# Pooled attention with a mixer: two score groups of three banks, long runs in the moves, loads in ScalarE's queue

### Which function is being tuned?

```
# q, k, v: [4, 8, 1152, 64] f32;  U [576, 32], V [32, 576], w_ch1 [512, 2048], w_ch2 [2048, 512]
q_pool = q.reshape(B, H, S // 2, 2, D).mean(axis=3)          # 576 queries a head
scores = (q_pool @ k.transpose) / sqrt(D)                    # 576 x 1152
attn   = exp(scores - max(scores));  attn /= (sum(attn) + 1e-9)
x      = (attn @ v) with the heads joined: [4, 576, 512]
u      = x + (x.T @ U @ V).T                                 # mixes positions
out    = u + relu(u @ w_ch1) @ w_ch2
```

### Which lines change?

The six score banks become two groups of three, used by tiles in turn; a tile has one maximum over 128x1152, one exponential, and two `probs` buffers instead of three. TensorE's step is always: scores of the next tile, transposes of this one, then a piece of the previous pair's values, all of them in the next pair now. The output's transposes go into the bank of the values' sums. `pT` and `stage` have the block index outside the key tile, so that each DMA moves one run of memory in each partition. Loads are issued by ScalarE between its tiles. GpSimd cuts queries before keys.

```diff
-            probs = [sb(f"probs{n}", [P, S]) for n in range(3)]
-            pT = [sb(f"pT{w}", [P, NKT, 4, SLOTS[w], BLOCK]) for w in range(2)]
-            stage = [sb(f"stage{w}", [P, LATE_KTS, 4, SLOTS[w], BLOCK]) for w in range(2)]
+            probs = [sb(f"probs{n}", [P, S]) for n in range(2)]
+            pT = [sb(f"pT{w}", [P, 4, NKT, SLOTS[w], BLOCK]) for w in range(2)]
+            stage = [sb(f"stage{w}", [P, 4, LATE_KTS, SLOTS[w], BLOCK]) for w in range(2)]
...
-            ps_late = [trio[n][:, 0:2, 0:C3] for n in range(2)]
-            ps_early, ps_probs = trio[0][:, 2:3, 0:C3], trio[1][:, 2:3, 0:C3]
-            ps_turn, ps_out = solo[1], solo[0]
+            ps_scores = [trio[n][:, :, 0:C3] for n in range(2)]
+            ps_out, ps_probs, ps_halves = solo[0], solo[1][:, 0:C3], solo[1][:, C3:BANK]
...
+            VALUES_AT = {0: (0, 6, 9), 1: (0, 0, 2), 2: (0, 2, 4), 3: (0, 4, 6),
+                         4: (1, 6, 9), 5: (1, 0, 2), 6: (1, 2, 4), 7: (1, 4, 6)}
+            COPY_AT = {3: 0, 7: 1}
+            Q_LOADS_AT, TURN_AT = 3, 8
...
-                            sp.dma_start(pT[w][c * BLOCK:(c + 1) * BLOCK, 0:LATE_KTS, a, :, :]
-                                         .rearrange("p k s n -> p k (s n)"),
-                                         stage[w][a * BLOCK:(a + 1) * BLOCK, :, c, :, :]
-                                         .rearrange("p k s n -> p k (s n)")).then_inc(moved[w][p], 16)
+                            sp.dma_start(pT[w][c * BLOCK:(c + 1) * BLOCK, a, 0:LATE_KTS, :, :]
+                                         .rearrange("p k s n -> p (k s n)"),
+                                         stage[w][a * BLOCK:(a + 1) * BLOCK, c, :, :, :]
+                                         .rearrange("p k s n -> p (k s n)")).then_inc(moved[w][p], 16)
...
                         if not (last and t == MID):
-                            for c in range(3):
-                                scores(*ahead, c, begin=first and t < MID)
-                        for c in range(LATE, 3):
-                            turn_probs(i, t, c, first)
-                        if t in W0_AFTER and not first:
-                            values(m - 1 + p, 1 - p, 0, W0_AFTER[t])
...
+                            scores(*ahead, begin=first and t < MID)
+                        turn_probs(i, p, t, first)
+                        if t in VALUES_AT and not first:
+                            values(m - 1 + p, 1 - p, *VALUES_AT[t])
...
-                    nc.scalar.activation(probs[t % 3][:, LATE * C3:S].rearrange("p (c n) -> p c n", c=3 - LATE), ps_early,
-                                         ACT.Exp, bias=neg_max[:, t:t + 1], accum_out=row_sum[:, p, 0, t:t + 1]
-                                         ).then_inc(probs_early, 1)
...
+                    nc.scalar.activation(probs[(p + t) % 2][:, :].rearrange("p (c n) -> p c n", c=3), score_banks(p, t),
+                                         ACT.Exp, bias=neg_max[:, t:t + 1], accum_out=row_sum[:, p, t:t + 1]
+                                         ).then_inc(probs_done, 1)
...
                     for t in range(NQT):
                         softmax(i, p, t, first)
                         if t in COPY_AT and not first:
                             copy_out(i - 1, COPY_AT[t])
-                        for c in range(LATE, 3):
-                            copy_probs(i, t, c, first)
+                        copy_probs(i, t, first)
+                        if t == Q_LOADS_AT and more:
+                            for x in range(2):
+                                act.wait_ge(q_added[x], i + 2)
+                                load_q(x, i + 2)
+                    if not last:
+                        if not first:
+                            act.wait_ge(out_full, 2 * i)
+                        for x in range(2):
+                            load_v(x, i + 1, 1 - p)
+                    if more:
+                        for x in range(2):
+                            act.wait_ge(k_cut[x], i + 2)
+                            load_k(x, i + 2)
...
-                    nc.vector.tensor_reduce(part_max[:, t, 0:1], late_bank(p, t), XY, ALU.max).then_inc(max_part, 1)
...
+                    nc.vector.tensor_reduce(neg_max[:, t:t + 1], score_banks(p, t), XY, ALU.max, negate=True
+                                            ).then_inc(max_ready, 1)
```

More of the change, by code:

```diff
@@ L119, in pooled_attention_mixer @@
             scores_full = sem("scores_full")
-            max_part, max_ready = sem("max_part"), sem("max_ready")
-            probs_early, probs_late = sem("probs_early"), sem("probs_late")
+            max_ready = sem("max_ready")
+            probs_done = sem("probs_done")
             probs_turned = sem("probs_turned")
-            pT_done = [sem(f"pT_done{c}") for c in range(3)]
+            pT_done = sem("pT_done")
             staged, early_used = sem("staged"), sem("early_used")
@@ L144, in tiles, with score_banks @@
                 return NQT * i + t
[L146 to L152, removed]
+            def score_banks(p, t):
+                return ps_scores[(p + t) % 2]
             def half_of(t):
@@ L223, in pair @@
                     move(i, p, 0)
[L224 to L234, removed]
                 each_pair(sp, pair)
-                sp.wait_ge(out_full, 2 * PAIRS - 2)
                 move(PAIRS - 1, 1, 1)
@@ L292, in pair @@
                     else:
-                        pool.wait_ge(scores_full, 3 * tiles(i, 0))
+                        pool.wait_ge(scores_full, tiles(i, 0))
+                        pool.wait_ge(k_cut[1], i + 1)
                     for x in range(2):
+                        cut_queries(x, i + 1, 1 - p)
+                    for x in range(2):
+                        if x == 1:
+                            pool.wait_ge(k_cut[0], i + 2)
                         cut_keys(x, i + 1, 1 - p)
-                        pool.wait_ge(k_cut[x], i + 2)
-                        cut_queries(x, i + 1, 1 - p)
                 each_pair(pool, pair)
@@ L310, in _, with scores @@
             def _(pe):
-                def scores(i, p, t, c, begin=False):
+                def scores(i, p, t, begin=False):
                     n = tiles(i, t)
-                    if c == 0 and t < 2:
+                    if t < 2:
                         pe.wait_ge(k_cut[t], i + 1)
                         pe.wait_ge(q_cut[t], i + 1)
[L317 to L320, removed]
+                    if not (begin and t < 2):
+                        pe.wait_ge(probs_done, n - 1)
@@ L321, in scores @@
                     parts = [(x, at, h) for x, at in query_cols(t) for h in range(2)]
-                    for e, (x, at, h) in enumerate(parts):
-                        mm = pe.matmul(chunk_bank(p, t, c), qT[x][p][h][:, at:at + P], kT[x][p][:, c * C3:(c + 1) * C3],
-                                       start=(e == 0), stop=(e == len(parts) - 1))
+                    for c in range(3):
+                        for e, (x, at, h) in enumerate(parts):
+                            mm = pe.matmul(score_banks(p, t)[:, c, :], qT[x][p][h][:, at:at + P],
+                                           kT[x][p][:, c * C3:(c + 1) * C3],
+                                           start=(e == 0), stop=(e == len(parts) - 1))
@@ L325, in scores, with turn_probs @@
                     mm.then_inc(scores_full, 1)
-                def turn_probs(i, t, c, first):
+                def turn_probs(i, p, t, first):
                     n = tiles(i, t)
-                    pe.wait_ge(probs_early, n + 1)
+                    pe.wait_ge(probs_done, n + 1)
                     if not (first and t == 0):
-                        pe.wait_ge(pT_done[c], n)
+                        pe.wait_ge(pT_done, n)
+                    if t == 0 and not first:
+                        if not (isinstance(i, int) and i == 1):
+                            pe.wait_ge(x_ready, i - 1)
@@ L333, in turn_probs, with values @@
                     for m in range(3):
-                        kt = 3 * c + m
-                        mm = pe.transpose(ps_probs[:, c - LATE, m * P:(m + 1) * P],
-                                          probs[t % 3][:, kt * P:(kt + 1) * P], ident[:, :])
+                        kt = LATE_KTS + m
+                        mm = pe.transpose(ps_probs[:, m * P:(m + 1) * P], probs[(p + t) % 2][:, kt * P:(kt + 1) * P],
+                                          ident[:, :])
                     mm.then_inc(probs_turned, 1)
-                def values(m, p, w, piece):
+                def values(m, p, w, lo, hi):
@@ L341, in values @@
                     i = 2 * m + p
-                    lo, hi = PIECES[piece]
-                    if piece == 0:
+                    if lo == LATE_KTS:
                         for x in range(2):
                             pe.wait_ge(v_in[x][p], 16 * (m + 1))
-                        for c in range(LATE, 3):
[L347 to L351, removed]
```

(137 more changed lines are left out.)

39 lines of the change are left out of this document (7 added, 32 removed).

### Where does the old version spend its time?

The page is one execution under the profiler, slowest core; times in us unless marked ns, Lnnn a source line. Parts: engine busy times, 40 slices in busy tenths (PEclk is TensorE's granted clock), DMA queues, the critical chain, the costliest instruction groups (busy, mean ns, idle before and its releaser), DMA issues. The chain is left out here.

```text
span 938.7 us, 15391 instructions
## 1 busy us (share of the span) xinstructions
PE 875.1 (93%) x5408; PEld 715.8 (76%) x5408; DVE 486.9 (52%) x831; ACT 385.6 (41%) x911; POOL 344.0 (37%) x209
## 2 busy tenths in 40 slices
PE   4969989999989799898998999999999999999998
PEld 3646767767767577676764789998989998989997
DVE  5948868789878888778852521321221321321111
ACT  4746756666657666666641441111111111111110
POOL 5578466866568665786204651000000000000000
PEclk9989999999999999999999999999999999999999
DMA  6687877899786988889556600000000000000101
GB/s 251 167 206 216 232 220 198 210 243 244 214 223 180 243 230 222 207 202 240 141 134 198 222 1 1 35 1 1 35 1 1 34 0 0 34 0 5 30 1 34
DMA packets 129666, 118.60 MB, mean 126 GB/s; under 512 B 10336, under 2 KB 112736, under 8 KB 129632
## 3 DMA queue, kind: packets, MB, share of 16 engines
q1 hardware_dynamic: 129632, 118.14, 46.5%
HBM read 56.75 MB, written 4.72 MB: 65 GB/s over the span
## 5 line engine op out<-in xcount | busy, mean ns | idle before, releaser
L831 DVE SCALAR_TENSOR_TENSOR hT<-trio,hT 128x384 fp32r<-128x384 f32 x96 | 53.5, 557 | 274.4 <-ACT hT L775 274.4
L354 PE MATMUL solo<-pT,v_keysA 128*64 128x256 f32 x576 | 164.2, 397 | 28.7 <-DMA pT<-stage 27.4
L688 PE MATMUL trio<-w_hi,hT 128*128 128x512 f32 x576 | 179.1, 392 | 0.0
L775 ACT ACTIVATE hT<-trio 128x384 fp32r<-128x384 f32 x96 | 47.3, 492 | 306.2 <-PE trio L677 306.2
L502 DVE TENSOR_REDUCE part_max<-trio 128x1 f32<-128x768 f32 x144 | 136.2, 946 | 69.8 <-PE trio L323 68.8
L354 PE MATMUL solo<-pT,v_keysB 128*64 128x256 f32 x576 | 164.2, 397 | 0.0
L516 DVE STREAM_TRANSPOSE stage<-probs 128x768 f32<-128x768 f32 x144 | 139.9, 971 | 17.4 <-DMA pT<-stage 15.5
L677 PE MATMUL trio<-uT_hi,w_hi 128*128 128x384 f32 x384 | 131.0, 341 | 0.0
L677 PE MATMUL trio<-uT_lo,w_hi 128*128 128x384 f32 x384 | 129.4, 337 | 0.0
L677 PE MATMUL trio<-uT_hi,w_lo 128*128 128x384 f32 x384 | 128.8, 335 | 0.0
L449 ACT ACTIVATE probs<-trio,neg_max 128x768 f32<-128x768 f32 x144 | 128.8, 894 | 0.0
(11 more groups left out here) (83 smaller groups left out, 1476.5 us busy)
## 6 DMA issues: line engine op xcount, KB each, us to landing
pT<-stage SPq DMA_DIRECT2D x256, 120.0 KB, 3.8
pT<-stage SPq DMA_DIRECT2D x256, 96.0 KB, 2.2
q_rawA<-in_q_dram SPq DMA_DIRECT2D x16, 576.0 KB, 7.8
k_rawA<-in_k_dram SPq DMA_DIRECT2D x16, 576.0 KB, 6.8
q_rawB<-in_q_dram SPq DMA_DIRECT2D x16, 576.0 KB, 11.5
k_rawB<-in_k_dram SPq DMA_DIRECT2D x16, 576.0 KB, 9.2
w_raw<-in_moe_w_ch_dram SPq DMA_DIRECT2D x16, 512.0 KB, 9.6
v_keysA<-in_v_dram SPq DMA_DIRECT2D x16, 288.0 KB, 3.0
```

What stands on the lines that cost most here:

```text
L354: mm = pe.matmul(ps_out[x * D:(x + 1) * D, 0:2 * P].rearrange("p (a n) -> p a n", a=4), v_keys[x][p][:, kt, :], pT[w][:, kt, :, s:s + 2, : ...
L688: mm = pe.matmul(ps_acc[:, n, :], hT[:, a, f % 2, n * P:(n + 1) * P], w2[b][:, f, :], start=(f == 0 and e == 0), stop=(f == NF - 1 and e = ...
L775: nc.scalar.activation(hT[:, 0, f % 2, :], ps_h[:, f % 2, 0:C3], ACT.Relu).then_inc(h_hi, 1)
L831: nc.vector.scalar_tensor_tensor(out=hT[:, 1, f % 2, :], in0=ps_h[:, f % 2, 0:C3], scalar=0.0, in1=hT[:, 0, f % 2, :].bitcast(F32), op0=AL ...
```

### What were the times without the change?

| what | in the span |
|---|---|
| TensorE, VectorE, ScalarE, GpSimd busy | 93%, 52%, 41%, 37% |
| TensorE L335, three transposes, to the copy behind them | 0.70 us from the first load to the copy's start |
| ScalarE L459, copy of the transposed chunk | 144 of 492 ns |
| VectorE L516, block transpose of two chunks | 144 of 971 ns |
| TensorE L354 waits for the DMA pT<-stage, 60 to 520 us | 27.1 us in 12 waits, longest 8.3 |
| VectorE L516 waits for the DMA pT<-stage, 60 to 520 us | 15.5 us in 8 waits, longest 7.4 |
| DMA engines, 232 to 264 us | 0.86 busy, 217 GB/s |

### What was expected?

The prediction took the serial ring of exponential, transposes and copy as the bound, 28 us a pair against 30. Fifteen pairs give 27 us, the end 7, less some for the first pair: near 34, so 906 us, range 878 to 932.

### Did it help?

New time over old: 1.089, so slower.

The changed kernel takes 1023.3 us (1018.96 to 1027.16), the kernel before 939.6 us in the same job: ratio 1.089, 95% interval 1.082 to 1.095. It is slower by 84 us, outside the range of 878 to 932.

The account below looks back on a forecast made before the run.

Parts of the forecast that it names:

- one maximum of 1.35 and one exponential of 1.21 us: Per tile: two maxima (0.944, 0.545) and merge become about 1.35; two exponentials with sums (about 1.56) become 1.21 plus sum, about 1.3.
- a row of exponential, transposes, copy and next exponential: In each attention tile these stand one after another without overlap, 2.6 us a tile; over both score groups 2.7.
- that ring: The serial chain of exponential, transposes and copy to the next exponential, put at 2.6 to 2.7 us a tile.
- 27 us for the pairs: Gain over fifteen pairs of heads in the attention, at 28 us a pair against 30.
- 7 for the end: At the end of the attention, some 7 of the last output copy's 11.2 us of waiting were to go.
- the 34 forecast: Total gain: 27 us from fifteen pairs and 7 from the end, less some us for a slower first pair.
- add 3 to 4 us: Per pair, beyond nine tiles: tile 8's double scores, two output copies waiting for values, output's transposes; giving 28 us a pair.
- the 24.4 forecast for nine tiles: The nine tiles of one pair of heads at 2.7 us each, before the extras of 3 to 4 us.
- its sentence on the slow side: Serial ring, with loads waiting in ScalarE's order, takes 31 us a pair: about 950 us; slower by over 0.3% had chance 0.07.
- shorter moves: SyncE's moves in a sixth as many pieces: most of 27.1 us of values' waiting and some 7 at the end go.
- the 11.2 us for which the last copy of the output waits: At the attention's end, taken as waiting behind the last 16 moves; some 7 us of it expected to go.

### Why was the prediction wrong?

**The main cause.** ScalarE takes its instructions in the program's order, and the change put two kinds of foreign waiting in front of some exponentials. A pair of heads has nine steps, 0 to 8, one for each tile of queries. First, in steps 0, 3, 4 and 7 ScalarE's copies need the values that TensorE multiplies in the same step, and TensorE does those only after the tile's transposes: ScalarE stood idle for them 142.7 us, about 10 us a pair. One exponential had its maximum at 294.01 us and started at 299.00, behind such a copy. Second, ScalarE issues the loads between tiles: four loads at the end of a pair kept it from the next exponential for 2.12 us. With the values ahead of the transposes alone the kernel took 949 to 968 us, with the loads given back to SyncE alone 972 us, with both 905 us, against 1023 us as changed and 940 us before. So the order is worth 55 to 74 us, the loads 51 us, and the two together 119 us, more than the loss of 84.

**What held.** The prediction took one maximum of 1.35 and one exponential of 1.21 us; they took 1.352 and 1.221. It reckoned with a row of exponential, transposes, copy and next exponential of 2.6 to 2.7 us a tile, since the transposes can no longer hide beside the long exponential. In the first pair, without values, a tile took 2.33 us, so that ring was even shorter than forecast. (The parts that it named for the row, 1.3, 0.7 and 0.49 us, give 2.49, not 2.6; and its 27 us for the pairs and 7 for the end are 34 before anything is taken off for the first pair. Both are small beside the miss.) With both faults taken out, the kernel is 36 us faster than before, near the 34 forecast, but that is in part luck: all of it comes from the pairs, 27.4 us each instead of 30.0, and nothing from the end, where 7 us were forecast and the last copy of the output still waited 11.25 us. That the joined operations bring those 36 us is not shown, since that kernel also has another place for the values, and long runs in its moves.

**The step that failed: "add 3 to 4 us".** To nine tiles of 2.7 us the prediction added 3 to 4 us a pair for the double scores of the last tile, two output copies that wait for values, and the output's transposes. As measured, a pair took 35.5 us: 11 us above the 24.4 forecast for nine tiles, and 14.5 above nine tiles of 2.33 us as the first pair had them. About 3.7 us of that are the loads, told below. The two output copies alone waited 2.7 and 1.7 us. Overlooked were steps 0 and 4: there the copy of the transposed chunk writes over blocks that the previous pair's values are still to read, and in step 0 it waited up to 3.8 us for them, in step 4 up to 2.5. In the kernel before, those values had been done in an earlier step. That ScalarE's place in the order is what counts was tested with TensorE's order left as changed and the loads on SyncE: with the two output copies one step later the kernel fell from 972.2 to 939.7 us, 2.2 us a pair for 4.4 us of waits removed.

**The term that was left out of the sum: the loads.** The prediction named loads in ScalarE's order only in its sentence on the slow side, with 31 us a pair and 950 us; in its sum they stood at nothing, without a reason. They cost 51 us: with them on SyncE a pair was 3.7 us shorter, by the starts of the exponentials 0.7 us in step 3 and 1.8 in step 8, where they were issued, 0.9 us in step 0, where TensorE comes back from idle, and 0.5 in step 1. In one pair with the loads on ScalarE TensorE's granted clock was 0.91 in the mean: after 3.0 us without work it was 0.50, the lower of its levels, 1.2 of 2.4 GHz, and the values' matmuls followed each other at 0.43 us, where they took 0.22 later in the pair. With the loads on SyncE the clock of a pair was 1.00. How much of the 51 us the lower clock is was not separated.

**The term that was not there: shorter moves.** The prediction let long runs free the moves and gave the end of the attention 7 us, taking the 11.2 us for which the last copy of the output waits as a wait for the last 16 moves. That was a misreading: in the 18 us ahead of that copy TensorE was busy with values and the mixer for 17.5 us before and 17.8 us after, and waited for the moves only once, for 0.75 and 0.76 us. Shorter moves had under 1 us to give back there, and the wait stayed at 11.25 us. A move still took 0.72 us of the queue, and with the old short runs put back into the changed kernel it took 1016.9 us, no slower. The waits for moves, 27.1 us of TensorE and 15.5 us of the block transposes before, did go: to under 1 us in the slower changed kernel, and also in the kernel with the loads on SyncE and the output copied a step later, which at 939.7 us is as fast as the kernel before (0.8 us of weight loads, 3.9 us of block transposes). Whether the longer runs did that, or the values' new place in the next pair, is not shown. In the kernel of 905 us block transposes waited 22.5 us again, and TensorE's matmuls 4.6. The loads on ScalarE go with later moves: 120 KB landed in 6.3 us in the changed kernel, in 2.8 us with the loads on SyncE.

The Trainium skill, "DMA: Bandwidth & Descriptors", section "Issuing engines are not separate DMA queues", says that DMAs started by different engines run on the same 16 engines and interleave, and that a second issuing engine saves only issue time, "which is usually small relative to the DMA itself". The trace fits the first (6.3 against 2.8 us to landing with the loads on another engine or on the moves' own). On the second it shows the other side: the issue saved on SyncE was paid on ScalarE, where four loads held the next exponential back by 2.12 us.

### What carries over to other kernels?

Before an operation is put into an in-order engine's queue, ask what it waits for and what stands behind it: a copy that waits 3 us for another engine can hold up the next, independent exponential as long, though only part of it may come back (here 2.2 of 4.4 us). Where one engine's step is "produce for the partner, then do the rest", no instruction of the partner in the same step may need "the rest"; take it a step later, or do the rest first. Give DMA issues to an engine without work of its own, and estimate a pipeline from its steps, each with its last wait, not from one mean step with a sum of extras.

### What did the hardware show that was not expected?

- A move between partitions costs its queue about 0.7 us whether it has 192 runs of 512 or 640 bytes (0.71 us, 32 in 22.84) or 32 runs of 3 to 3.8 KB (0.72 us, 10 in 7.22).
- A load issue on ScalarE lasts 0.34 to 0.38 us in the trace, but with four of them between two exponentials ScalarE was 2.12 us without work, some 0.5 us each.
- A gap of 3.0 us on TensorE at the start of a pair was followed by matmuls at half speed (0.43 us instead of 0.22, granted clock 0.50); with the loads on SyncE the gap was 1.07 us and the clock stayed at 1.00. Step 0 was 0.9 us longer with the loads on ScalarE.
